# Attention and routing: rows of 520 stored whole, kv turned a step earlier, token numbers before the tile sets

**Profile.** The page is one execution under the profiler, slowest core; times in us unless marked ns, Lnnn a source line. Parts: engine busy times, 40 slices in busy tenths (PEclk is TensorE's granted clock), DMA queues, the critical chain, the costliest instruction groups (busy, mean ns, idle before and its releaser), DMA issues.

```text
span 1420.4 us, 21868 instructions
## 1 busy us (share of the span) xinstructions
PE 1258.0 (89%) x7584; PEld 1008.6 (71%) x7584; DVE 983.9 (69%) x2361; ACT 446.4 (31%) x804; POOL 386.0 (27%) x324
## 2 busy tenths in 40 slices
PE   6898617899899999999999318999999999999996
PEld 5787616787788888888887216677777777777884
DVE  2667694667567776777768687788878888886521
ACT  2656541222222222222222021233332323233421
POOL 2244335856442543634000001011111111111110
PEclk9999858999999999999999558999999999999998
DMA  9999227697413251542110032323223231414100
GB/s 216 252 269 290 99 71 280 192 372 233 131 65 109 85 164 46 164 117 83 41 46 23 8 119 61 114 81 119 88 100 110 78 132 62 147 40 148 46 30 19
DMA packets 70887, 172.07 MB, mean 121 GB/s; under 512 B 11624, under 2 KB 30136, under 8 KB 70144
## 3 DMA queue, kind: packets, MB, share of 16 engines
q1 hardware_dynamic: 46576, 108.61, 25.5%
q0 software_dynamic: 12112, 39.87, 8.7%
q10 hardware_dynamic: 12096, 22.19, 4.8%
HBM read 129.42 MB, written 41.23 MB: 120 GB/s over the span
## 4 chain that ended last, share of the span: by engine, by line
PE 71%; DVE 8%; POOL 8%; DMA 7%; issue 5%; ACT 1%; SPq 0%; POOLq 0%; ACTq 0%; DVEq 0%
PE bank L756 53%; PE bank L828 4%; PE bank L774 4%; POOL w_lo L591 3%; POOL xrow L599 2%; DMA xst<-x_rows,tok_i 2%; PE bank L884 2%; PE bank L821 2%; DMA x_sorted<-xst 1%; PE kv_ps L682 1%; POOL w_hi L589 1%; PE o_ps L716 1%; DMA w_sb<-in_moe_w 1%; PE bank L811 1%; DMA x_rows<-xrow 1%
## 5 line engine op out<-in xcount | busy, mean ns | idle before, releaser
L1382 DVE SCALAR_TENSOR_TENSOR bank<-bank,factor,wg2b 128x512 f32<-128x512 f32 x336 | 254.7, 758 | 10.4
L1348 DVE TENSOR_TENSOR hT_lo<-bank,hT_hi 128x512 fp32r<-128x512 f32 x150 | 96.5, 685 | 170.1 <-ACT hT_hi L1090 169.0
L1047 ACT ACTIVATE h<-bank 128x512 f32<-128x512 f32 x166 | 99.3, 599 | 312.5 <-PE bank L756 308.4
L756 PE MATMUL bank<-w_hi,xT_hi 128*128 (+1 forms) x600 | 175.8, 415 | 8.9 <-POOL w_lo L591 6.0
L646 POOL DMA_INDIRECT xg<-y_rows,gat_i x40 | 40.0, 1001 | 496.0 <-DVE sca_i L1505 382.6
L756 PE MATMUL bank<-w_lo,xT_hi 128*128 (+1 forms) x600 | 174.5, 406 | 0.0
L756 PE MATMUL bank<-w_hi,xT_lo 128*128 (+1 forms) x600 | 167.4, 400 | 0.0
L756 PE MATMUL bank<-w_hi,hT_hi 128*128 (+1 forms) x600 | 160.6, 410 | 5.5 <-DVE score L1385 4.0
L756 PE MATMUL bank<-w_lo,hT_hi 128*128 (+1 forms) x600 | 158.9, 402 | 0.0
L756 PE MATMUL bank<-w_hi,hT_lo 128*128 (+1 forms) x600 | 155.5, 398 | 0.0
L591 POOL TENSOR_TENSOR w_lo<-w_sb,w_hi 128x1024 fp32r<-128x1024 f32 x56 | 134.2, 2397 | 4.5
(11 more groups left out here) (256 smaller groups left out, 1810.2 us busy)
## 6 DMA issues: line engine op xcount, KB each, us to landing
w_sb<-in_moe_w SPq DMA_DIRECT2D x112, 512.0 KB, 5.6
y_rows<-y ACTq DMA_DIRECT2D x43, 256.0 KB, 2.7
x_sorted<-xst SPq DMA_DIRECT2D x41, 260.0 KB, 5.5
xg<-x_sorted ACTq DMA_DIRECT2D x41, 260.0 KB, 2.7
k_sb<-in_k SPq DMA_DIRECT2D x16, 576.0 KB, 18.5
v_sb<-in_v SPq DMA_DIRECT2D x16, 576.0 KB, 18.8
q_sb<-in_q SPq DMA_DIRECT2D x8, 1152.0 KB, 21.5
x_rows<-xrow POOLq DMA_DIRECT2D x16, 576.0 KB, 8.1
```

The costliest lines, as they stand in the source:

```text
L756: mm = pe.matmul(ps, a[:, i % chunks, :], b[:, i % chunks, cols], start=(i == 0), stop=(i == 3 * chunks - 1))
L1047: act.activation(h[:, half * HALF:(half + 1) * HALF], h_ps[half][:, :], ACT.Copy if short else ACT.Relu).then_inc(s_h, 1)
L1348: dve.tensor_tensor(hT_lo[:, half * 4:(half + 1) * 4, :].rearrange("p a b -> p (a b)"), th_ps[half][:, :], hT_hi[:, half * 4:(half + 1) * ...
L1382: ch.link(dve.scalar_tensor_tensor(out=prod_ps[:, :], in0=y1_ps[t % 2][:, :], scalar=factor[:, t:t + 1], in1=wg2b[:, e, :], op0=ALU.mult, ...
```

**Timings so far.**

| what | value |
|---|---|
| time, median of 3 | 1419.92 us (1414.05 to 1421.82) |
| profiled execution | 1422.12 us, span 1420.4 us |
| TensorE busy, whole span | 1258.0 us (89%) |
| VectorE busy | 983.9 us (69%) |
| ScalarE busy | 446.4 us (31%) |
| GpSimd busy | 386.0 us (27%) |
| granted TensorE clock, mean | 0.938 of full |
| first gather of rows for the first MoE | at 216.80 us |

**Reference program.**

```python
# q, k, v: (8, 8, 576, 64) float32; x: (4608, 512); 8 experts, F = 1024
kv = einsum('bhsd,bhse->bhde', k, v)
out = einsum('bhsd,bhde->bhse', q, kv)
x = out / sqrt(mean(out * out, -1) + 1e-6) * g_norm        # then to rows: token, head * 64 + d
# first MoE: top-1 expert by x @ w_gate, factor = probability * sigmoid(x @ w_output_gate)[e]
x[mask] = factor * (relu(x[mask] @ w1[e]) @ w2[e])
# second MoE: pairs of token and expert in falling order of x @ w_gate2, 576 tokens per expert
out[mask] = relu(x[mask] @ w21[e]) @ w22[e]
```

**Patch.** The row tiles in SBUF get 520 columns, the last 8 set to zero once, and GpSimd stores whole rows; SyncE's factor stores wait until all row stores have landed. ScalarE copies kv of a batch one step earlier, and TensorE turns it ahead of that step's o matmuls. GpSimd waits for each of its scalings and not only for the third. VectorE makes the token numbers first and the tile parities after them, with a semaphore of their own.

```diff
@@ -255,6 +255,7 @@
         s_ohb = sem("slot_onehots")
         s_ids = sem("ids_done")
         s_route = sem("routed")
+        s_par = sem("tile_sets_known")
         s_wl = sem("weights_loaded")
         s_wp = [sem(f"piece_loaded{i}") for i in range(PIECES)]
         s_xs = [sem(f"rows_staged{i}") for i in range(STAGED)]
@@ -316,10 +317,10 @@
             def rest_of_set(name, taken_by):
                 sbe(name, [P, KC * F + FC * DM - taken_by])
 
-            xrow = [sbe(f"xrow{i}", [PT, CT, DM]) for i in range(2)]
+            xrow = [sbe(f"xrow{i}", [PT, CT, XW]) for i in range(2)]
             kvgb = [sbe(f"kvgb{i}", [P, HP, P + 4 * E]) for i in range(2)]
             kvT = sbe("kvT", [P, HP, P])
-            rest_of_set("rest_of_high0", 2 * CT * DM + 2 * HP * (P + 4 * E) + HP * P)
+            rest_of_set("rest_of_high0", 2 * CT * XW + 2 * HP * (P + 4 * E) + HP * P)
 
             k_sb = [sbe(f"k_sb{i}", [PT, H, CT * D]) for i in range(2)]
             rest_of_set("rest_of_high1", 2 * H * CT * D)
@@ -504,13 +505,15 @@
             for n in range(2):
                 load_half(0, n, s_wl)
             sp.wait_ge(s_fa, 1)
+            for n in range(2):
+                sp.wait_ge(s_xst[n], 16 * B)
             for b in range(B):
                 sp.dma_start(x_rows[b * S:(b + 1) * S, DM:XW].rearrange("(p c) n -> p c n", c=CT),
                              fac[:, b * CT:(b + 1) * CT, :]).then_inc(s_fst, 16)
             sp.wait_ge(s_wgc, 1)
             sp.dma_start(wg2_rows[0, :, :], h[0:E, 0:DM]).then_inc(s_wgs, 16)
             sp.wait_ge(s_wgs, 16)
-            sp.wait_ge(s_route, 1)
+            sp.wait_ge(s_par, 1)
             sp.wait_ge(s_fst, 16 * B)
             for i in range(2):
                 sp.wait_ge(s_xf[i], 16)
@@ -595,14 +598,14 @@
             for b in range(B):
                 pool.wait_ge(s_rin, b + 1)
                 for c in range(CT):
-                    xv = xrow[b % 2][:, c, :].rearrange("p (h d) -> p h d", d=D)
+                    xv = xrow[b % 2][:, c, 0:DM].rearrange("p (h d) -> p h d", d=D)
                     pool.tensor_tensor(xv, xv, rin[b % 2][:, c * H:(c + 1) * H].unsqueeze(2).to_broadcast([PT, H, D]),
                                        ALU.mult).then_inc(s_xn, 1)
+                    pool.wait_ge(s_xn, b * CT + c + 1)
                     if c % third == third - 1:
                         n = c // third
-                        pool.wait_ge(s_xn, b * CT + c + 1)
                         wait_pos(pool, s_xst[n], b * 16)
-                        pool.dma_start(x_rows[b * S:(b + 1) * S, 0:DM].rearrange("(p c) n -> p c n", c=CT)[:, n * third:(n + 1) * third, :],
+                        pool.dma_start(x_rows[b * S:(b + 1) * S, :].rearrange("(p c) n -> p c n", c=CT)[:, n * third:(n + 1) * third, :],
                                        xrow[b % 2][:, n * third:(n + 1) * third, :]).then_inc(s_xst[n], 16)
             for n in range(2):
                 pool.wait_ge(s_xst[n], 16 * B)
@@ -705,6 +708,14 @@
                                           q2[x % 2][:, hp * P:(hp + 1) * P], ident[0:PT, 0:PT])
                     mm.then_inc(s_qt, 1)
 
+                e, c = at_step(s, LAG_T)
+                if e is not None and c == 0:
+                    pe.wait_ge(s_kvc, (e + 1) * 2)
+                    wait_pos(pe, s_kgc, e)
+                    for hp in range(HP):
+                        mm = pe.transpose(kt_ps[:, 0, hp * P:(hp + 1) * P], kvgb[e % 2][:, hp, 0:P], ident[:, :])
+                    mm.then_inc(s_kt, 1)
+
                 e, c = at_step(s, LAG_O)
                 if e is not None:
                     x = e * CT + c
@@ -716,14 +727,6 @@
                         mm = pe.matmul(o_ps[x % 2][0:PT, hp // 2, hp % 2 * (P + 4 * E):(hp % 2 + 1) * (P + 4 * E)],
                                        qT[x % 2][:, hp, :], kvgb[e % 2][:, hp, :], start=True, stop=True)
                     mm.then_inc(s_o, 1)
-
-                e, c = at_step(s, LAG_T)
-                if e is not None and c == 0:
-                    pe.wait_ge(s_kvc, (e + 1) * 2)
-                    wait_pos(pe, s_kgc, e)
-                    for hp in range(HP):
-                        mm = pe.transpose(kt_ps[:, 0, hp * P:(hp + 1) * P], kvgb[e % 2][:, hp, 0:P], ident[:, :])
-                    mm.then_inc(s_kt, 1)
 
 
             pe.wait_ge(s_tot, 1)
@@ -829,7 +832,7 @@
                     mm.then_inc(s_th, 1)
 
 
-            pe.wait_ge(s_route, 1)
+            pe.wait_ge(s_par, 1)
             pe.sem_inc(s_l2, 1)
 
             def weights_of(t, both):
@@ -984,7 +987,7 @@
                     act.activation(w_hi[:, 1, cols], w_sb[:, 0, cols], ACT.Copy).then_inc(s_fhi, 1)
 
             for s in range(STEPS_A + 1):
-                e, c = at_step(s, LAG_T)
+                e, c = at_step(s, LAG_T - 1)
                 if e is not None and c == 0:
                     act.wait_ge(s_kv, (e + 1) * 2)
                     wait_pos(act, s_o, (e - 1) * CT)
@@ -1165,6 +1168,7 @@
             link(dve.tensor_tensor(thr0[:, 0, :], thr0[:, 0, :], thr0[:, 1, :], ALU.bitwise_xor))
             for i in range(2):
                 dve.memset(kvgb[i][:, :, :], 0.0).then_inc(s_clr, 1)
+                ch.inc(dve.memset(xrow[i][:, :, DM:XW], 0.0))
             ch.inc(dve.memset(gate_bd[:, :, :], 0.0))
             ch.inc(dve.tensor_copy(payload2[:, :, 0:2], slots_i[:, :, :]))
             link(dve.tensor_copy(payload1[:, :], ids_i[:, :]))
@@ -1199,7 +1203,7 @@
                     dve.wait_ge(s_o, x + 1)
                     if c % 3 == 0:
                         wait_pos(dve, s_xst[c // 3], (e - 1) * 16)
-                    dve.tensor_tensor(xrow[e % 2][:, c, :].rearrange("p (a b n) -> p a b n", a=2, b=2), o_cols(x, 0, P),
+                    dve.tensor_tensor(xrow[e % 2][:, c, 0:DM].rearrange("p (a b n) -> p a b n", a=2, b=2), o_cols(x, 0, P),
                                       g_sb[:, :, :].rearrange("p a d -> p (a d)").unsqueeze(1).unsqueeze(1).to_broadcast([PT, 2, 2, P]),
                                       ALU.mult).then_inc(s_oe, 1)
 
@@ -1305,6 +1309,10 @@
                 dve.tensor_tensor(ra1[:, gs, :, 0], oha1[:, gs, :],
                                   payload1[:, gs].unsqueeze(2).to_broadcast([PT, n_all, T1]), ALU.mult).then_inc(s_ohb, 1)
 
+            dve.wait_ge(s_ids, 1)
+            link(dve.tensor_copy(ids[:, :, :].rearrange("p a b -> p (a b)"), bank[2][:, 0:2 * T1]))
+            link(dve.scalar_tensor_tensor(out=idf[:, :], in0=ids[:, :, 1], scalar=float(CT), in1=ids[:, :, 0], op0=ALU.mult, op1=ALU.add))
+            dve.tensor_scalar(tok_i[:, :], idf[:, :], float(MIDDLE - CT), None, ALU.add).then_inc(s_route, 1)
             link(dve.tensor_scalar(ends_i[:, :], ends[0:1], 1.0, None, ALU.add))
             link(dve.tensor_tensor(te[:, :, :], ends[0:1].unsqueeze(1).to_broadcast([1, T1, E]),
                                    iota[0:1, 0:T1].unsqueeze(2).to_broadcast([1, T1, E]), ALU.is_le))
@@ -1313,11 +1321,7 @@
             ch.inc(dve.tensor_copy(tile_par[:, 1, :], tef[:, :]))
             link(dve.tensor_scalar(tile_wait[:, :], tef[:, :], float(PIECES), float(PIECES), ALU.mult, ALU.add))
             link(dve.tensor_scalar(tile_par[:, 1, :], tile_par[:, 1, :], 1, None, ALU.bitwise_and))
-            link(dve.tensor_scalar(tile_par[:, 0, :], tile_par[:, 1, :], 1, None, ALU.bitwise_xor))
-            dve.wait_ge(s_ids, 1)
-            link(dve.tensor_copy(ids[:, :, :].rearrange("p a b -> p (a b)"), bank[2][:, 0:2 * T1]))
-            link(dve.scalar_tensor_tensor(out=idf[:, :], in0=ids[:, :, 1], scalar=float(CT), in1=ids[:, :, 0], op0=ALU.mult, op1=ALU.add))
-            dve.tensor_scalar(tok_i[:, :], idf[:, :], float(MIDDLE - CT), None, ALU.add).then_inc(s_route, 1)
+            dve.tensor_scalar(tile_par[:, 0, :], tile_par[:, 1, :], 1, None, ALU.bitwise_xor).then_inc(s_par, 1)
             link(dve.tensor_scalar(cap_v[:, :], ids[:, :, 1], 1.0, 0.5, ALU.min, ALU.subtract))
             link(dve.tensor_scalar(cap_v[:, :], cap_v[:, :], 2 * MASKED, None, ALU.mult))
             dve.wait_ge(s_route, 1)
```

**Outcome.** New time over old: 0.9934, so faster.

Over 18 executions of each kernel the median went from 1420.26 to 1410.13 us, ratio 0.9934 (95% interval 0.9919 to 0.9950): 10.1 us faster. (The ratios in this document are not quotients of the two medians beside them, and the two can differ by 2 us; by the ratio the gain is 9.4 us.) The profiled execution took 1408.05 us, its span is 1406.3 us (1420.4 before). Single executions of one kernel lie up to 10 us apart (1404.03 to 1414.43 us for the changed one), so a difference of two profiled executions is not the change's size; medians and ratios are.

A forecast was written before the change was run, and what follows sets the result against it. Attention, up to about 217 us, was held by engines handing pieces over beside full DMA, then by TensorE's matmuls. Terms 5 + 4 + 0.9, about 10 us, gave 1410 us, range 1401 to 1418.

The forecast's parts named there:

- Nothing was expected to be won behind them: After about 217 us TensorE's matmuls run nearly without a gap: earlier gains pass to the end unchanged, none are added.
- Idle at the batch boundary: Attention, TensorE before turning kv and before gate columns: 1.0 us saved per batch, 8 us, DMA taking back about 3.
- The long wait for one store: Attention, VectorE waiting 7.27 us for batch 4's store: whole rows give it a larger DMA share, saving 4 us.
- Token numbers first: End of routing: token numbers copied at 215.14 us though the matmuls behind them end at 214.16 us; 0.9 us saved.
- GpSimd has room for its waits: GpSimd's scalings in attention: waiting for each costs some 0.3 us per scaling, on an engine that has room.
- The way to the other side: Factor stores wait for late row stores (14.10 us), delaying first gathers; with ScalarE delay about 1427 us; chance of slower 0.05.

**Why the prediction was right on the time and wrong on a step.**

**The time.** 1410 us was forecast, 1410.13 us measured (ratio 0.9934, 0.9919 to 0.9950). The agreement to a tenth of a microsecond is luck, as the terms below show. In the profiled pair the first gather starts 10.17 us earlier (216.80 to 206.63 us) and the first expert matmuls 9.70 us. Nothing was expected to be won behind them. The pair has 4.40 us there, 3.72 us of it in TensorE's busy time, at a granted clock of 0.96 in place of 0.95; whether that belongs to the change is not shown.

**The main cause** is a shorter attention stage, and kv copied a step earlier and turned ahead of the o matmuls is the part that is shown: alone it is worth 5.4 us (ratio 0.9962, 0.9942 to 0.9982), and taken out of the changed kernel it costs 4.5 us (0.9966 in place of 0.9934). Rows stored whole are worth 4.4 us with the earlier kv (ratio 0.9965 without them) and nothing measurable without it (0.9996 alone, 0.9977 to 1.0015). How they come to that is open, and the intervals are too wide to say for sure that they need the earlier kv.

**Idle at the batch boundary, 8 us less 3 us of DMA: right in kind and in the net size.** TensorE's idle before turning kv went from 0.59 to 0 us and before the gate columns from 0.86 to 0.54 us, 0.91 us of the 1.0 us counted. Two g_norm scalings of VectorE across the boundary come 2.90 us apart (129.07 to 131.97) in place of 3.71 us (133.66 to 137.37): 0.81 us a batch, seven times, where eight were counted. VectorE's waits for row stores rose from 13.8 to 16.9 us in the pair; over ten traces they are 8.3 to 13.8 us with kv late and 13.6 to 19.4 us with kv early (9.6 us with the weight loads held back), so the give-back is there and its size is loose. The term of 5 us measured 4.5 to 5.4 us, but the pieces do not add up to that: seven times 0.81 us less 3.1 us is 2.6 us. Between the inverse roots of batches 0 and 4 four of five traces with kv early take 70.8 to 72.4 us (the fifth 76.4 us), the five with kv late 73.5 to 77.7 us.

**The long wait for one store, 4 us of 7.27 us: this step failed.** Whole rows were to give the store a larger share of the DMA engines and so let it land sooner. The wait was 7.75 us after the change, the store 14.05 us under way (14.10 before). The larger share did come. Over 6 us from the store's first packet on the queue of the row stores had 29.8% of the engines' time, 22.7% before: it and the load queue moved packet for packet (122 to 131, and 135 to 133 before), and its packets were larger (0.69 MB in 122, 0.55 MB in 135). In seven traces the weights stood beside the store like this, and the share was 28.2 to 29.8% with whole rows and 22.7 to 24.6% with three pieces. What the step left out is the time ahead of the first packet: 6.2 us in the changed kernel, in which the load queue moved 1.47 MB and the store nothing, and 5.1 us before, with 1.43 MB. The packet size of the store can't help there. Without whole rows but with all else of the change the wait was 8.14 us, so in the traces they took off 0.4 us.

What goes with such a wait was left out too. TensorE stood still for a part of it, and from that stall on its granted clock was at its lower level for 13.7 us before and for 6.8 us after the change (0.50, 1.2 GHz), and from batch 5's inverse roots to batch 6's it took 21.66 and 18.64 us.

The term still came out near its size, 4.4 us, and that is luck as far as the runs show. The first gather came 3.04 us earlier with whole rows than without (209.67 to 206.63 us), of which 1.18 us are there at the inverse roots of batch 0, before the first row store is issued, and 1.27 us come between batches 0 and 4. The stores of batches 2 and 4 took 8.74 and 14.05 us with them, 9.62 and 15.19 us without, but VectorE waited 16.9 us in all for stores with them and 15.3 us without. Where the 4.4 us arise was not settled (the intervals allow 1.4 to 7.4 us).

With the two 2 MB weight loads held back until the stores had landed, the long wait was gone from the trace, the clock stayed at 1.00 there, and the time was 1406.20 us, ratio 0.9898 (0.9873 to 0.9923). A trace of the changed kernel without GpSimd's waits had no long wait either (2.31 us), with the weights not held back: its row stores moved beside small packets of k, v and q, with 52.8% of the engines' time. So the wait depends on what stands in the load queue at that moment, and it differs from execution to execution.

The Trainium skill, "DMA: Bandwidth & Descriptors", section "Queues, rings and completion order", says that each DMA engine goes round its queues and drains a packet of one before the next. The trace agrees from 133.5 us on (122 packets of the row stores, 131 of the loads, over 6 us). Between 127.3 and 133.5 us it doesn't: the loads had 114.9%, the store nothing. The measurement decides; what kept the store out in that stretch was not found.

**Token numbers first, 0.9 us: right for the gather, half of it for TensorE.** From batch 7's inverse roots to the token numbers it is 0.93 us shorter with this part alone. The first expert matmuls start 8.65 us after the start of the last routing matmuls, 9.12 us before, 0.47 us less: they now wait 1.88 us for VectorE, which makes w_lo behind the tile parities, where they waited 0.88 us for ScalarE. The whole kernel's time (ratio 0.9993, 0.9975 to 1.0010) is too coarse to show either.

**GpSimd has room for its waits: right, their size not.** Three scalings take 3.29 us with the waits and 3.05 us without, 0.1 us each where 0.3 us was counted. Without them the changed kernel takes the same (0.9931, with them 0.9934), and alone they give 1.0006.

**The way to the other side did not come.** The last row stores landed 3.9 to 4.0 us after their issue, not 14.10 us. The factor stores, which now wait for them, were issued at 189.04 us, 5.45 us in all; that leaves 12 us to the first gather.

**What to carry to other kernels.**

When one hand-over of a pipeline gets shorter, ask what its buffers wait for next; here part of the gain went to waits for stores. Try each part by taking it out of the whole as well as alone, since the two can differ, and set the difference against both intervals before you call it an effect. Before you count on a store getting a larger share of busy DMA engines, read its queue in windows of a few microseconds: find its first packet, and what is moved ahead of it. Bulk loads that are not needed yet may be better issued after it. And compare several traces before you explain one wait: the same one was 2.3 us in one and 7.75 us in another of nearly the same kernel.

**What the runs showed of the hardware that was not expected.**

- A store of 0.6 MB on GpSimd's queue, issued while SyncE's queue had loads outstanding, moved nothing until 1.4 to 1.6 MB of loads had gone: 6.2 us and 850 packets in the changed kernel, 5.1 us and 321 packets before, 3.9 us and 115 packets where only weights stood ahead. After that the two queues moved packet for packet, so the store's share followed its packet size: 29.8% with whole rows, 22.7% without, beside the weights. With the weight loads held back it moved 0.51 MB in 3 us.
- After TensorE had stood still behind VectorE's 7.27 us wait for a store, its granted clock was at the lower level for 13.7 us (144.9 to 158.6 us); behind the 7.75 us wait of the changed kernel for 6.8 us (141.9 to 148.7 us).
- GpSimd's scalings hold a VectorE operation that reads two SBUF tensors. A 96x48 operation took 3.73 us in place of 0.24 us, as long as GpSimd went from one scaling to the next without a wait; with a wait after each, the holds were 1.82 us at most in that stretch. The g_norm scaling, with one of its inputs in PSUM, stayed at 668 to 694 ns throughout. The Trainium skill, "GPSIMD Engine Reference", section "Key points", says that GpSimd shares its SBUF interfaces with VectorE, in contention with VectorE's instructions that have two SBUF inputs; these rows agree.
- GpSimd's own part of issuing a row store fell from 723 ns (three pieces) to 544 ns (whole rows).
